# Key casts on ScalarE, and a new order of loads and routing steps, in an attention and mixture-of-experts kernel

### Which function is being tuned?

```python
# attention: 4 batches, 8 heads, 576 tokens, head size 64, window 128
scores = scale * np.matmul(q, k.transpose(0, 1, 3, 2))
scores = np.where(mask, scores + bias[None], -1000000000.0)
attn = softmax(scores)
x = (attn @ v), as 2304 rows of 512
# top-1 experts: 8 experts, 512 -> 1024 -> 512
expert_idx = np.argmax(x @ w_gate, axis=1)
x[mask] = gate_w[mask, None] * (np.maximum(x[mask] @ w1[e], 0.0) @ w2[e])
# all 4 experts of the second mixture, 512 -> 1024 -> 512
out += p[:, e:e + 1] * (np.maximum(x @ w1[e], 0.0) @ w2[e])
```

### Which lines change?

For pairs 11 to 15 the high part of the keys is no longer loaded: ScalarE casts it from the raw load, two copies a pair, and GpSimd's load brings the queries alone. The third raw weight chunk of the first expert is loaded before the v load of the last pair, where it came after it; it still waits for the first split. Five warm-up matmuls before the second head of the first duo are gone. The ranks of a batch are made, and read, one duo earlier. The three steps that end in the tile reaches (`miss`, `jumps`, `reaches`) ran in three duos, 9, 10 and 11 after the batch, and now run together in the duo 13 after it.

```diff
--- before.py
+++ after.py
@@ -253,6 +253,7 @@
         second_hi = sem("second_hi")
         qk_lo = sem("qk_lo")
         k_split = sem("k_split")
+        k_cast = sem("k_cast")
         first_split = sem("first_split")
         alibi_made = sem("alibi_made")
         scores_ready = sem("scores_ready")
@@ -344,13 +345,13 @@
         RAW_AFTER = NP - 3
         TURN_EARLY = DUOS + 2
         WARM_FIRST = 5
-        WARM_SECOND = 5
         PIECES = [(1, 0), (1, 1), (0, 0), (0, 1)]
         SPLIT_AT = [PIECES[0:2], PIECES[2:4]]
         ZEROS_MADE = 7
         CONSTS = 9
         RANKS_AT = 512 - 2 * QT * E1
         SHARE_AT = 18
+        ACT_CASTS = 11
         ALIBI_AT = 8
         EXPS_AT = 4
 
@@ -480,6 +481,9 @@
                     for i in range(EARLY):
                         sp.dma_start(xs_dram[e * CAP + i * P:e * CAP + (i + 1) * P, :], zeros[:]).then_inc(zeroed, 16)
 
+                if n == NP - 1:
+                    load_raw(2, first)
+
                 sp.wait_ge(pv_done, (n - 1) * QT)
                 load_v(n, n % 2)
                 if n == RAW_AFTER:
@@ -489,7 +493,6 @@
                     apart(sp)
                 if RAW_AFTER <= n < RAW_AFTER + 2:
                     load_raw(n - RAW_AFTER, first)
-            load_raw(2, first)
 
             sp.wait_ge(scattered, 16 * QT * (B - 1))
             for i in range(EARLY):
@@ -563,8 +566,9 @@
 
             def load_qk_hi(p):
 
-                pool.dma_start(qkh[:, hi_buffer(p)].rearrange("p a h s -> p (a h s)"),
-                               qk[:, bass.ds(p * (4 * S), 4 * S)]).then_inc(qk_hi[hi_buffer(p)], 16)
+                parts = 1 if p >= ACT_CASTS else 2
+                pool.dma_start(qkh[:, hi_buffer(p), 0:parts].rearrange("p a h s -> p (a h s)"),
+                               qk[:, bass.ds(p * (4 * S), parts * 2 * S)]).then_inc(qk_hi[hi_buffer(p)], 16)
 
             def split_qk(p, k):
 
@@ -578,6 +582,8 @@
                 if p > 1:
                     pool.wait_ge(qk_in[k], raw_loads_of(p))
                     pool.wait_ge(qk_hi[at], (p + 1) // 3 * 16)
+                if p >= ACT_CASTS:
+                    pool.wait_ge(k_cast, 2 * (p - ACT_CASTS + 1))
                 g.tensor_tensor(kl[:, k], qk_sb[:, k, 1], qkh[:, at, 1].bitcast(F32),
                                 ALU.subtract).then_inc(k_split, 1)
 
@@ -901,6 +907,12 @@
                 for b in batch_due(j, EXPS_AT):
                     act.wait_ge(shifted, b + 1)
                     a.activation(exp_l[:, :, 0:E1], shift_l[:], ACT.Exp).then_inc(exps, 1)
+                n = j // QT + 2
+                if j % QT == QT - 1 and ACT_CASTS <= n < NP:
+                    act.wait_ge(scores_ready, (n - 2) * QT)
+                    act.wait_ge(qk_in[n % 2], raw_loads_of(n))
+                    for h in range(2):
+                        a.copy(qkh[:, hi_buffer(n), 1, h], qk_sb[:, n % 2, 1, h]).then_inc(k_cast, 1)
                 if j == TURN_EARLY + 1:
                     x_high(0)
             act.wait_ge(shifted, B)
@@ -1340,13 +1352,13 @@
                 v.tensor_copy(reach[:, 0, :], tt[:, 5, 0:nt + EARLY]).then_inc(reach_made, 1)
 
             CHOICE = {13: (most_rows, choose, exchange), 14: (name_places, name_first), 18: (exchange_counts, exchange_rows)}
-            AHEAD = {9: (miss,), 10: (jumps,), 11: (reaches,)}
+            AHEAD = {13: (miss, jumps, reaches)}
             ROUTE = {3: (shift, pick, mark), 5: (gate_sum, gate_share), 7: (count,), 8: (add_ranks, put)}
 
             for j in range(DUOS + LAGS):
                 if j < DUOS:
                     mask_scores(2 * j)
-                for b in batch_due(j, 7):
+                for b in batch_due(j, 6):
                     read_ranks(b)
                 if j < DUOS:
                     mask_scores(2 * j + 1)
@@ -1577,9 +1589,6 @@
                     if j == 0 and hd == 0:
                         pe.wait_ge(first_split, 1)
                     elif t == 0:
-                        if n == 0:
-                            for i in range(WARM_SECOND):
-                                mm(ps[:, 4, 0:2 * P], ident[:], mask[:], start=True, stop=True)
                         pe.wait_ge(qk_lo, n + 1)
                     o = ps[0:m, j % BANKS, hd * 2 * P:hd * 2 * P + w]
                     lhs = qkh[:, hi_buffer(n), 0, hd, t * P:t * P + m]
@@ -1657,7 +1666,7 @@
                     pv(j - PV_LAG)
                 if 0 <= j - BACK_LAG < DUOS:
                     back(j - BACK_LAG)
-                for b in batch_due(j, 6):
+                for b in batch_due(j, 5):
                     pe.wait_ge(consts, CONSTS)
                     rank(b)
                 if j == TURN_EARLY:
```

### Where does the old version spend its time?

One profiled execution on the slowest core, in us unless ns is written; L12 is line 12 of the kernel. 1 busy time (PEld: TensorE's weight loads), 2 busy tenths in 40 slices (PEclk: granted clock), 3 DMA queues, 4 the chain that ended last, 5 costly groups with the idle time before them and its releaser, 6 DMA issues.

```text
span 1224.9 us, 19290 instructions
## 1 busy us (share of the span) xinstructions
PE 1187.1 (97%) x6456; PEld 1033.6 (84%) x6457; DVE 707.8 (58%) x1589; ACT 430.9 (35%) x910; POOL 802.3 (66%) x541
## 2 busy tenths in 40 slices
PE   8999899899999999999999999999999999999996
PEld 6777677688888888889999999999999999999995
DVE  5677767222222237666666666666666666666664
ACT  5666552111121234333333333333333333333330
POOL 5557665756666665558767877568668676666662
PEclk8999789999999999999999999999999999999998
DMA  7989776988888903222222233221311221122201
GB/s 261 284 286 306 276 252 237 352 284 311 311 309 316 351 32 96 78 70 86 78 69 69 69 104 108 74 86 41 107 63 61 78 98 66 65 69 69 70 35 51
DMA packets 47853, 184.70 MB, mean 151 GB/s; under 512 B 10016, under 2 KB 16160, under 8 KB 31392
## 3 DMA queue, kind: packets, MB, share of 16 engines
q1 hardware_dynamic: 28880, 111.95, 26.8%
q0 software_dynamic: 9536, 59.59, 13.6%
q10 hardware_dynamic: 9360, 12.17, 3.0%
HBM read 164.40 MB, written 19.36 MB: 150 GB/s over the span
## 4 chain that ended last, share of the span: by engine, by line
PE 90%; DMA 3%; DVE 2%; issue 2%; POOL 1%; ACT 0%; POOLq 0%; ACTq 0%; another core or an unknown queue 0%; SPq 0%; DVEq 0%
PE ps L1844 32%; PE ps L1787 28%; PE ps L1701 9%; PE ps L1685 9%; PE ps L1614 3%; DMA x_rows<-x_by_expert 2%; PE ps L1630 2%; PE ps L1598 2%; PE ps L1712 1%; PE ps L1586 1%; PE ps L1587 1%; PE ps L1646 1%; PE ps L1740 0%; DMA qk_raw<-q_k_turned 0%; POOL w_split L640 0%
## 5 line engine op out<-in xcount | busy, mean ns | idle before, releaser
L1540 DVE SCALAR_TENSOR_TENSOR out_sums<-ps,share_token,out_sums 128x512 f32<-128x512 f32 x270 | 202.5, 750 | 134.7 <-PE ps L1844 133.6
L1844 PE MATMUL ps<-w_hi,h_hi 128*128 128x512 f32 x576 | 226.7, 394 | 0.0
L1844 PE MATMUL ps<-w_hi,h_lo 128*128 128x512 f32 x576 | 226.3, 393 | 0.0
L1787 PE MATMUL ps<-x_hi,w_hi 128*128 128x384 f32 x672 | 224.8, 334 | 1.2 <-DVE h_lo L1524 1.2
L1844 PE MATMUL ps<-w_lo,h_hi 128*128 128x512 f32 x576 | 225.9, 392 | 0.0
L1787 PE MATMUL ps<-x_lo,w_hi 128*128 128x384 f32 x672 | 224.8, 335 | 0.0
L1787 PE MATMUL ps<-x_hi,w_lo 128*128 128x384 f32 x672 | 224.8, 334 | 0.0
L760 POOL TENSOR_TENSOR w_lo<-w_raw,w_hi 128x1024 fp32r<-128x1024 f32 x48 | 115.2, 2401 | 160.5 <-ACT w_hi L1019 160.4
L640 POOL TENSOR_TENSOR w_split<-w_raw,w_split 128x2048 fp32r<-128x2048 f32 x31 | 142.2, 4592 | 68.8 <-DMA w_split<-weights 41.6
L1046 ACT ACTIVATE h_hi<-ps 128x384 fp32r<-128x384 f32 x192 | 90.4, 492 | 206.3 <-DVE ps L1509 152.1
L755 POOL TENSOR_TENSOR w_lo<-w_raw,w_hi 128x1024 fp32r<-128x1024 f32 x48 | 116.0, 2417 | 55.1 <-ACT w_hi L1030 55.0
(11 more groups left out here) (232 smaller groups left out, 1894.3 us busy)
## 6 DMA issues: line engine op xcount, KB each, us to landing
w_raw<-weights SPq DMA_DIRECT2D x80, 1024.0 KB, 4.9
w_split<-weights POOLq DMA_DIRECT2D x32, 1024.0 KB, 9.3
qk_split<-q_k_turned POOLq DMA_DIRECT2D x14, 1152.0 KB
qk_raw<-q_k_turned SPq DMA_DIRECT2D x14, 576.0 KB, 4.6
v<-v_tiles SPq DMA_DIRECT2D x16, 320.0 KB
y_sorted<-y ACTq DMA_DIRECT2D x20, 256.0 KB, 3.7
x_rows<-x_by_expert ACTq DMA_DIRECT2D x19, 256.0 KB, 5.1
x_by_expert<-zeros SPq DMA_DIRECT2D x16, 260.0 KB, 9.1
```

What stands on the lines that cost most here:

```text
L1540: v.scalar_tensor_tensor(out=a_, in0=ps[:, 4 + t % 3, :], scalar=share_, in1=a_, op0=ALU.mult, op1=ALU.add).then_inc(acc_done, 1)
L1787: last = mm(ps[:, bank, 0:HALF_T], wt[:, w, c * P:(c + 1) * P], xt[:, c, x, :], start=(k == 0), stop=(k == 3 * KC - 1))
L1844: last = mm(ps[:, 4 + t % 3, :], ht[:, f, t * P:(t + 1) * P], wt[:, f, :], start=(k == 0), stop=(k == n - 1))
```

### What were the times without the change?

| what | value |
|---|---|
| median time of 3 executions | 1220.99 us (1219.24 to 1226.46) |
| time of the profiled execution | 1226.46 us |
| span in its profile | 1224.9 us |
| mean granted TensorE clock | 0.981 |
| PE busy | 1187.1 us (97%) |
| DVE busy | 707.8 us (58%) |
| ACT busy | 430.9 us (35%) |
| POOL busy | 802.3 us (66%) |
| stretch 100 to 120 us: PE, DMA share | 20.00 us, 1.00 |
| stretch 140 to 160 us: PE, DMA share, granted clock | 18.14 us, 1.04, 0.74 |
| stretch 180 to 200 us: PE, DMA share, granted clock | 18.20 us, 0.70, 0.90 |
| stretch 220 to 240 us: PE, DMA share, granted clock | 14.31 us, 1.04, 1.00 |

### What did the forecast say?

TensorE runs back to back from about 240 us; before that, small waits between engines set the pace, chiefly at the seam. Terms 9 - 2 - 1 + 1 + 1 - 2 = +6 us gave 1227 us, range 1219 to 1236.

### Did it help?

The kernel now needs 0.74% more time.

The changed kernel took 1226.12 us (median of 10 executions, 1222.43 to 1233.89), the kernel before 1218.12 us in the same comparison (10 executions, 1210.22 to 1226.46). The ratio is 1.0074 with a 95% interval of 1.0045 to 1.0102: slower by three quarters of a per cent, about 9 us (the two medians as they stand differ by 8.0 us).

What follows compares the result with a forecast made beforehand.

Steps and rivals of the forecast that it cites:

- The seam term of 9 us: Between attention and first expert: later reaches delay the first split, so v lands late and the last pair's product starts 9 us later.
- The 2 us back at the seam: Between attention and first expert: some 2 us may come back because weight traffic is shifted by only 5 us.
- The casts, 1 us: In attention: five pairs of 1.14 us casts go to ScalarE, mostly into its idle time, costing 1 us.
- the lighter traffic, 2 us back: In attention: half of GpSimd's query-key loads vanish for five pairs, relieving the DMA engines, 2 us back.
- The second warm-up, 1 us back: Before the second head: the 2.21 us warm-up leaves, counted as 1 us back because that head's split was ready late.
- The earlier ranks, 1 us: In attention: ranking a duo earlier makes TensorE wait for VectorE's norms, costing 1 us.
- The other side: At the seam: late v costs little, landing within 2 us of an earlier split; lighter traffic shortens waits; about 1216 us.

### Why was the prediction nearly right, and what in it was wrong?

The prediction was 1227 us, 6 us slower, with 1219 to 1236 as its range. Measured were 1226.12 us and a ratio of 1.0074 (1.0045 to 1.0102), some 9 us slower. Direction, place and mechanism held; several terms of the sum did not, and that their errors partly cancel is luck.

**The main cause.** The loss is made at the seam between attention and the first expert, by two edits together: the third raw weight load, which waits for GpSimd's first weight split, was put ahead of the last pair's v load in the sync engine's program, and the tile reaches (a small table that VectorE makes), for which that split waits, were moved two duos (steps of the attention pipeline) back. With both undone and the rest of the change kept, the kernel took 1216.56 us, ratio to the kernel before 0.9994 (0.9953 to 1.0035); with both in, 1.0074. In the trace of the changed kernel v is issued at 168.18 us, TensorE starts the last pair's first product at 173.50, and had been idle for 11.75 us; in the kernel before v was issued 16 us ahead of that load, and the product did not wait for it.

The seam in all eight traces, each from the first scatter of the third batch of tokens (differences of start times, single traces):

| kernel | v behind split | reaches late | to the last pair's first product | to the first weight matmul | ratio |
|---|---|---|---|---|---|
| before | no | no | 13.20 us | 21.58 us | 1 |
| before with the casts alone | no | no | 10.55 us | 20.16 us | 0.9964 |
| changed, both undone | no | no | 9.73 us | 20.19 us | 0.9994 |
| before, reaches late alone | no | yes | 10.87 us | 25.01 us | 1.0048 |
| changed, v in time | no | yes | 9.64 us | 24.93 us | 1.0033 |
| before, v behind the split alone | yes | no | 18.92 us | 29.87 us | 1.0036 |
| changed, reaches early | yes | no | 17.54 us | 28.98 us | 1.0038 |
| changed | yes | yes | 18.89 us | 30.18 us | 1.0074 |

The traces group by the two columns (v behind split: its load waits for the split; reaches late: made two duos later). The late v makes the product 7 to 9 us later than in the undelayed kernels other than the profiled one of before, and the first weight matmul 9 to 10 us later than 20.2 us. Late reaches alone leave the product where it was, but TensorE then waits 5.76 and 5.91 us for the early rows, and the weight matmul is 5 us later. Both together cost 10.0 us (30.18 - 20.19), hardly more than the late v alone: in these traces they don't add up, since one wait hides in the other.

**How the two edits share the loss stays open.** By the medians each costs the same and they do add up: v alone 1.0036, reaches alone 1.0048, both 1.0074. The traces put 9 and 5 us on them. The intervals, 0.6 to 0.9% wide, hold either reading. One more thing keeps it open: in the three traces with the late v the scatter from which I count came at 154.61, 156.16 and 157.52 us, in the other five at 161.36 to 170.06. The earlier scatter goes with one place: near 72 to 80 us VectorE loses 3.0 to 3.1 us in a small copy or cast, and the v load that follows is issued 12.8 to 14.2 us after the one before it, in all five traces with the old order of loads; in the three with the new order that time is missing, and the v loads there are 9.0 us apart. If the order of the loads has a part in that, it gives back some 4 to 5 us ahead of the seam. That would fit what the late v alone cost by the medians (about 4.5 us), but not the 9 us of both edits. Nothing in the program up to that point says how, these are single traces, and no run tests it. My expectation that v was most of it was not borne out by the times.

**The seam term of 9 us: right in size, with errors that hid in it.** The prediction took the last pair's first product to start at 184.77 us. That line is the second tile of the pair; the first, which has one key block and so four instructions, starts at 183.26, so that v landing at 193.6 us would have meant 10.3 us and not 9. It also foresaw the reaches 5 us later. From the scatter to the start of their last step it takes 6.9 to 8.4 us in the five traces with early reaches and 10.9 and 11.2 us in two of the three with late ones, so the shift is 2.5 to 4.3 us. In the changed kernel's own trace it is 8.25 us (162.86 - 154.61), where the kernel before has 8.36 (178.42 - 170.06): not later at all, since an idle time of VectorE is missing there. In the other seven traces it stands ahead of the same copy of two heads, with 2.3 to 3.0 us, put down to a remote engine in five of them and to TensorE in two. The copy in the kernel before and, second, in the changed kernel:

```profile
177.33 0.29 DVE L1160 COPY heads_t<-ps 128x128 f32<-128x128 f32 x1 [2.80 <-remote]
157.03 0.29 DVE L1172 COPY heads_t<-ps 128x128 f32<-128x128 f32 x1 [0.36 <-PE ps L1623]
```

What makes this idle time, and whether the change has a part in its absence, was not tested. With it missing v was issued 13.6 us after the scatter (168.18 - 154.61), where the prediction had 18.7 (188.8 - 170.06).

**What the sum left out: TensorE's clock.** The delay of the product by 5.7 us (18.89 - 13.20) had grown to 8.6 us at the first weight matmul (30.18 - 21.58). From that product to that matmul, the changed kernel and, second, the kernel before (busy time and number of instructions of PE, PEld, DVE, ACT and POOL, then clock, DMA share, GB/s):

```profile
173.50:184.79 11.29, 10.53 (x61) 7.21 (x61) 3.40 (x14) 1.54 (x3) 3.54 (x1) 0.60 0.56 207
183.26:191.64 8.38, 7.09 (x61) 4.88 (x61) 3.39 (x14) 2.64 (x8) 7.79 (x2) 0.96 0.85 286
```

The same number of matmul instructions took 11.29 us at a granted clock of 0.60 and 8.38 us at 0.96: 2.9 us longer, with 3.4 us more of busy time (10.53 - 7.09). In the 8 us of the wait the clock was 0.53, and eight products took 1.05 us on the chain where they took 0.59 at full clock. Against the kernel with both edits undone the delay grew less, from 9.2 us at the product (18.89 - 9.73) to 10.0 at the weight matmul, since that kernel, also at 0.96, waited 2.65 us for its early rows in between, which the changed one did not. The Trainium skill, "TensorE: Matmul & The Clock Gate", section "What's actually happening", says that "the default state is throttled, and activity releases the throttle"; the trace agrees, with 0.60 in the 12 us after the idle time and 1.00 from 185 us on.

**The 2 us back at the seam, from weight traffic that shifts less: not seen.** From the first weight matmul to the second mixture's first matmul the kernel before took 269.3 us (460.97 - 191.64) and the changed one 268.1 (452.84 - 184.79), but the other six traces lie between 266.4 and 273.7, so 1.3 us is no evidence. Without these 2 us back the sum would have been 8 us, nearer to the 9 measured.

**The casts, 1 us, and the lighter traffic, 2 us back: the casts were in the way more than foreseen, and still cost nothing in sum.** The prediction put them mostly into ScalarE's idle time. With the casts alone they are on the chain of waits all five times, 5.2 us together (1.01 + 1.14 + 0.78 + 1.14 + 1.14), and GpSimd's key subtraction waited 8.1 us for them. Yet that kernel took 1212.05 us, ratio 0.9964 (0.9923 to 1.0006). The net of one us gained that was forecast lies inside; that lighter DMA traffic pays for the casts is an inference, and no run took the traffic away alone.

**The second warm-up, 1 us back: half of it.** The first exponentials of ScalarE began at 11.58 us before and at 11.01 in the changed kernel, 0.57 us of the 2.21 that the warm-up took, because the second head's split ended at 9.96.

**The earlier ranks, 1 us: not isolated.** Casts, warm-up and ranks together gave 0.9994 and the casts alone 0.9964; the intervals overlap, so the ranks' own cost stays open.

**The other side.** The prediction's way to 1216 us was that v would land within 2 us of an earlier split. Counted from the scatter the split began no more than 0.1 us earlier (8.50 against 8.61 us), and v's first product came 5.3 us after v's issue.

### What carries over to other kernels?

On an engine that issues loads in program order, a wait holds back every load behind it: before a load that waits is moved forward, list what now stands behind it and when the first user of each needs it. Price such a wait with TensorE's slower clock after it, here 2.9 us over 61 matmul instructions. And count a seam from an event close by, and read it in more than one trace, since two executions of one kernel can differ by more than the effect.

### What did the runs show of the hardware that was not expected?

Executions of the unchanged kernel ranged from 1206.71 to 1227.84 us over the comparisons, so two executions of one kernel differ by more than the effect measured here. Over the eight traces, each of a kernel of its own, the time up to the first scatter of the third batch spreads over 15.5 us (154.61 us in the changed kernel, 170.06 in that of before) and the time after it over 8 us. VectorE loses 2 to 3 us at several places there, as idle time or inside a small instruction, and they come back at the same places of the program: ahead of one copy of two heads in seven traces of eight, and in one small cast or the copy right behind it in five. One line is the same small cast with and without such a time inside it; both kernels have the same VectorE program up to that point. With the reaches late alone:

```profile
71.66 3.05 DVE L1292 CAST token_place<-route_small 128x5 uint32<-128x5 f32 x1
```

and with v behind the split alone:

```profile
76.79 0.17 DVE L1294 CAST token_place<-route_small 128x5 uint32<-128x5 f32 x1
```

In the first kernel the next v load is issued 14.2 us after the last (70.14 to 84.36), in the second 9.0 us (75.27 to 84.23): 3 us in VectorE, a TensorE idle time of 2.22 us, and the slower clock after it. What the 3 us are was not tested.
